# Attention scores as pairs of 64-row matmuls on the two halves of TensorE's rows

## The edit

Each head's keys are now stored once: their first 288 on partitions 0 to 63, their last 288 on partitions 64 to 127, high parts in the first half of a row of the buffer and low parts in the second. The queries are stored on both halves, high parts in one buffer and low parts in another, `q_lo`, which replaces `k_lo`. A unit's scores are six matmuls of 64 rows in place of four of 128 rows: for each of the three products (high by high, low by high, high by low) one on rows 0 to 63 for the first bank and one on rows 64 to 127 for the second. The loads bring each half of the keys to its own partitions, 864 numbers a partition in place of 1152, and GpSimd's split works on the narrower keys and on all 128 partitions of the queries.

```diff
--- before.py
+++ after.py
@@ -81,7 +81,7 @@
     sem = lambda name: program.enter_context(nc.semaphore(name))
 
     raw, split = heads
-    k_lo = sb("k_lo", [P, 6, S], F32R)
+    q_lo = sb("q_lo", [P, 6, S], F32R)
     v_main = sb("v_main", [P, 3, KM, P])
 
 
@@ -134,17 +134,27 @@
     pt_flat = pt[:].rearrange("p a b c -> p (a b c)")
     scaled = pt_flat[:, 0:2 * (S - 2 * P)].rearrange("p (a s) -> p a s", a=2)
     first_qk = pt_flat[:, 3 * P * (2 * KM + 2) - 4 * S:3 * P * (2 * KM + 2)].rearrange("p (a b s) -> p a b s", a=2, b=2)
-    first_q, first_k = first_qk[:, :, 0], first_qk[:, :, 1]
+    first_q, first_k = first_qk[:, :, 0], first_qk[:, :, 1, 0:HALF]
+
+    def head_cols(tensor, hd):
+
+        return tensor[:, hd].rearrange("p b s -> p (b s)")[:, 0:S + HALF]
+
+    def keys_high(hd):
+        return split[:, hd % 6, 1, 0:HALF]
+
+    def keys_low(hd):
+        return split[:, hd % 6, 1, HALF:S]
 
     def scores(n, rows):
         return psum[0:rows, 2 * (n % 3):2 * (n % 3) + 2, 0:HALF]
 
     def load_first_keys(engine, a, h):
-        engine.dma_start(first_k[D * h:D * h + D, a], qk[a, :, 1]).then_inc(first_k_in[a], 16)
+        engine.dma_start(first_k[D * h:D * h + D, a], qk[a, h, :, S:S + HALF]).then_inc(first_k_in[a], 16)
 
     def load_first_queries(engine, piece, h):
         engine.dma_start(first_q[D * h:D * h + D, :, QUERIES[piece]],
-                         qk[0:2, :, 0, QUERIES[piece]].rearrange("a d s -> d a s")).then_inc(first_q_in[piece], 16)
+                         qk[0:2, h, :, QUERIES[piece]].rearrange("a d s -> d a s")).then_inc(first_q_in[piece], 16)
 
     def halves(ap):
         return ap.rearrange("p (a b) -> p a b", a=2)
@@ -202,7 +212,7 @@
                 until(sp, split_ready, 2 * p + a - 3)
                 if p > 1:
                     for h in range(2):
-                        sp.dma_start(raw[D * h:D * h + D, a], qk[p * 2 + a]).then_inc(qk_in[a], 16)
+                        sp.dma_start(head_cols(raw, a)[D * h:D * h + D], qk[p * 2 + a, h]).then_inc(qk_in[a], 16)
                 if a == 0 and p > 2:
                     load_w1(p - 2)
 
@@ -228,7 +238,7 @@
                 load_first_queries(sp, piece, h)
         for a in range(2):
             for h in range(2):
-                sp.dma_start(raw[D * h:D * h + D, a], qk[2 + a]).then_inc(qk_in[a], 16)
+                sp.dma_start(head_cols(raw, a)[D * h:D * h + D], qk[2 + a, h]).then_inc(qk_in[a], 16)
         sp.wait_ge(zero_ready, 1)
         load(0)
         load_w1(0)
@@ -257,13 +267,13 @@
         pool.wait_ge(tau_ready, 1)
         pool.wait_ge(first_q_in[2], 32)
         pool.wait_ge(first_q_split[1], 1)
-        nc.gpsimd.tensor_tensor(scaled[D:P], first_q[D:P, :, QUERIES[2]],
-                                q_scale[D:P].unsqueeze(2).broadcast_to([D, 2, S - 2 * P]), ALU.mult
+        nc.gpsimd.tensor_tensor(scaled[:], first_q[:, :, QUERIES[2]],
+                                q_scale[:].unsqueeze(2).broadcast_to([P, 2, S - 2 * P]), ALU.mult
                                 ).then_inc(rest_scaled, 1)
         pool.wait_ge(rest_scaled, 1)
         pool.wait_ge(first_q_hi, 3)
-        low = split[D:P, 0:2, 0, QUERIES[2]]
-        nc.gpsimd.tensor_tensor(low, scaled[D:P], low.bitcast(F32), ALU.subtract).then_inc(first_q_split[2], 1)
+        nc.gpsimd.tensor_tensor(q_lo[:, 0:2, QUERIES[2]], scaled[:], split[:, 0:2, 0, QUERIES[2]].bitcast(F32),
+                                ALU.subtract).then_inc(first_q_split[2], 1)
         pool.wait_ge(first_q_split[2], 1)
 
         def work(p):
@@ -280,17 +290,17 @@
 
                 if p > 2:
                     until(pool, s_ready, UNITS * (p - 2) - 1 + a)
-                hi, q_in, k_in = split[:, hd % 6], raw[:, a, 0], raw[:, a, 1]
+                hi, q_in, k_in = split[:, hd % 6], raw[:, a, 0], raw[:, a, 1, 0:HALF]
                 nc.gpsimd.tensor_tensor(q_in, q_in, q_scale[:].broadcast_to([P, S]), ALU.mult).then_inc(part_done, 1)
                 until(pool, part_done, parts + 1)
-                nc.gpsimd.tensor_tensor(hi, raw[:, a], one[:].unsqueeze(2).broadcast_to([P, 2, S]),
-                                        ALU.mult).then_inc(part_done, 1)
+                nc.gpsimd.tensor_tensor(head_cols(split, hd % 6), head_cols(raw, a),
+                                        one[:].broadcast_to([P, S + HALF]), ALU.mult).then_inc(part_done, 1)
                 until(pool, part_done, parts + 2)
-                nc.gpsimd.tensor_tensor(k_lo[:, hd % 6], k_in, hi[:, 1].bitcast(F32),
-                                        ALU.subtract).then_inc(part_done, 1)
+                nc.gpsimd.tensor_tensor(keys_low(hd), k_in, keys_high(hd).bitcast(F32), ALU.subtract
+                                        ).then_inc(part_done, 1)
                 until(pool, part_done, parts + 3)
-                nc.gpsimd.tensor_tensor(hi[D:P, 0], q_in[D:P], hi[D:P, 0].bitcast(F32),
-                                        ALU.subtract).then_inc(split_ready, 1)
+                nc.gpsimd.tensor_tensor(q_lo[:, hd % 6], q_in, hi[:, 0].bitcast(F32), ALU.subtract
+                                        ).then_inc(split_ready, 1)
 
         def w1_low(c):
             until(pool, w1_hi_done, c + 1)
@@ -332,11 +342,13 @@
 
             until(pe, probs_done, n - 2)
             hd, rows = (2 * pair + a) % 6, slice(Q_START[b], Q_START[b] + Q_ROWS[b])
-            for h in range(2):
-                out = psum[0:Q_ROWS[b], 2 * (n % 3) + h, 0:HALF]
-                cols = slice(h * HALF, (h + 1) * HALF)
-                nc.tensor.matmul(out, split[:, hd, 0, rows], split[:, hd, 1, cols], start=True, stop=False)
-                mm = nc.tensor.matmul(out, split[:, hd, 0, rows], k_lo[:, hd, cols], start=False, stop=True)
+            products = [(split[:, hd, 0, rows], keys_high(hd)), (q_lo[:, hd, rows], keys_high(hd)),
+                        (split[:, hd, 0, rows], keys_low(hd))]
+            for i, (queries, keys) in enumerate(products):
+                for h in range(2):
+                    part = slice(D * h, D * h + D)
+                    mm = nc.tensor.matmul(psum[0:Q_ROWS[b], 2 * (n % 3) + h, 0:HALF], queries[part], keys[part],
+                                          start=(i == 0), stop=(i == 2))
             mm.then_inc(s_ready, 1)
 
         def transpose_main(m, a):
@@ -473,7 +485,7 @@
 
         def first_keys_high(a):
             act.wait_ge(first_k_in[a], 32)
-            nc.scalar.copy(split[:, a, 1], first_k[:, a]).then_inc(first_k_hi, 1)
+            nc.scalar.copy(keys_high(a), first_k[:, a]).then_inc(first_k_hi, 1)
 
         def first_queries_high(piece):
             act.wait_ge(first_q_in[piece], 32)
@@ -562,16 +574,15 @@
 
         def first_keys_low(a):
             dve.wait_ge(first_k_hi, a + 1)
-            nc.vector.tensor_tensor(k_lo[:, a], first_k[:, a], split[:, a, 1].bitcast(F32),
+            nc.vector.tensor_tensor(keys_low(a), first_k[:, a], keys_high(a).bitcast(F32),
                                     ALU.subtract).then_inc(first_k_split, 1)
 
         def first_queries_low(piece):
 
-            low = split[D:P, 0:2, 0, QUERIES[piece]]
             dve.wait_ge(first_q_hi, piece + 1)
-            nc.vector.scalar_tensor_tensor(out=low, in0=first_q[D:P, :, QUERIES[piece]], scalar=q_scale[D:P],
-                                           in1=low.bitcast(F32), op0=ALU.mult, op1=ALU.subtract
-                                           ).then_inc(first_q_split[piece], 1)
+            nc.vector.scalar_tensor_tensor(out=q_lo[:, 0:2, QUERIES[piece]], in0=first_q[:, :, QUERIES[piece]],
+                                           scalar=q_scale[:], in1=split[:, 0:2, 0, QUERIES[piece]].bitcast(F32),
+                                           op0=ALU.mult, op1=ALU.subtract).then_inc(first_q_split[piece], 1)
 
         first_keys_low(0)
         first_queries_low(0)
@@ -1317,7 +1328,7 @@
     queries = q.reshape(heads, S, D).transpose(0, 2, 1)
     keys = keys.reshape(heads, S, D).transpose(0, 2, 1)
     values = {
-        "qk": np.stack([queries, keys], axis=2),
+        "qk": np.stack([np.concatenate([queries, keys[:, :, h * HALF:(h + 1) * HALF]], axis=2) for h in range(2)], axis=1),
         "v": v.reshape(PAIRS, 2, S, D).transpose(0, 2, 1, 3).reshape(PAIRS, S, P),
         "tau": np.broadcast_to(np.asarray(tau), (P, 1)),
         "w1": moe_w_ch1.reshape(DB, P, 4, DM).transpose(0, 2, 1, 3).reshape(PAIRS, P, DM),
```

## The program it belongs to

```python
# q, k, v: (4, 8, 576, 64) float32; tau = 0.02
scores = (q @ k.transpose(0, 1, 3, 2)) / sqrt(64)
thresh = scores.max(-1, keepdims=True) - tau
scores = where(scores >= thresh, scores, -1e9)
attn = exp(scores - scores.max(-1, keepdims=True))
attn = attn / (attn.sum(-1, keepdims=True) + 1e-9)
x = (attn @ v)                       # heads joined: (4, 576, 512)
u = x + (x.transpose(0, 2, 1) @ U @ V).transpose(0, 2, 1)      # U: 576 x 32
y = u + maximum(u @ w_ch1, 0) @ w_ch2                          # 512 -> 2048 -> 512
gate = sigmoid(causal depthwise convolution of y, 5 taps)
out = (gate * (y @ w_val)) @ w_out
```

## Where the time went without the edit

| | value |
|---|---|
| median of 3 runs | 823.09 us (822.61 to 823.88) |
| span of the profiled execution | 820.7 us |
| PE busy | 814.5 us (99%), 6922 matmuls |
| PE weight loads busy | 773.2 us (94%) |
| VectorE busy | 438.5 us (53%) |
| ScalarE busy | 396.2 us (48%) |
| GpSimd busy | 401.7 us (49%) |
| chain that ended last | PE 96% |
| score matmuls, busy | 103.7 us (by the high part of k) and 89.5 us (by the low part) |

### Profiler output for the unedited kernel

One profiled execution on the slowest core, in us unless ns is written; L12 is line 12 of the kernel. 1 busy time (PEld: TensorE's weight loads), 2 busy tenths in 40 slices (PEclk: granted clock), 3 DMA queues, 4 the chain that ended last, 5 costly groups with the idle time before them and its releaser, 6 DMA issues.

```text
span 820.7 us, 17555 instructions
## 1 busy us (share of the span) xinstructions
PE 814.5 (99%) x6922; PEld 773.2 (94%) x6922; DVE 438.5 (53%) x994; ACT 396.2 (48%) x1020; POOL 401.7 (49%) x294
## 2 busy tenths in 40 slices
PE   8999999999999999999999999999999999999998
PEld 7899888989889899999999999999999999998987
DVE  7999999999999864423232322413224123366231
ACT  7999999999999843212111211212212112334232
POOL 5999877888775100190470831905509248057000
PEclk9999999999999999999999999999999999999999
DMA  6454444334432022000000000000000103122221
GB/s 168 114 131 117 116 100 116 99 87 110 105 87 69 15 74 82 26 1 31 1 30 1 1 30 1 1 30 2 30 1 1 56 14 94 59 84 96 82 81 65
DMA packets 28768, 49.37 MB, mean 60 GB/s; under 512 B 5456, under 2 KB 15248, under 8 KB 28688
## 3 DMA queue, kind: packets, MB, share of 16 engines
q1 hardware_dynamic: 25648, 43.18, 19.8%
q10 hardware_dynamic: 3040, 5.08, 1.7%
HBM read 38.81 MB, written 8.85 MB: 58 GB/s over the span
## 4 chain that ended last, share of the span: by engine, by line
PE 96%; POOL 2%; DVE 1%; DMA 0%; issue 0%; SPq 0%; ACT 0%; POOLq 0%; ACTq 0%
PE psum L181 11%; PE psum L833 8%; PE psum L832 8%; PE psum L834 8%; PE psum L819 8%; PE psum L817 8%; PE psum L818 8%; PE psum L338 7%; PE psum L349 7%; PE psum L339 5%; PE psum L1121 2%; PE psum L1122 2%; PE psum L1123 2%; PE psum L1138 2%; PE psum L1139 2%; PE psum L1140 2%
## 5 line engine op out<-in xcount | busy, mean ns | idle before, releaser
L965 DVE SCALAR_TENSOR_TENSOR h_lo<-psum,h_hi 128x288 fp32r<-128x288 f32 x128 | 58.6, 458 | 243.0 <-ACT h_hi L886 243.0
L886 ACT ACTIVATE h_hi<-psum 128x288 fp32r<-128x288 f32 x128 | 52.7, 412 | 254.5 <-PE psum L819 253.8
L819 PE MATMUL psum<-u_split,w_lo 128*128 128x288 f32 x508 | 150.4, 296 | 0.0
L817 PE MATMUL psum<-u_split,w_hi 128*128 128x288 f32 x508 | 150.2, 296 | 0.0
L818 PE MATMUL psum<-u_split,w_hi 128*128 128x288 f32 x508 | 150.0, 295 | 0.0
L1039 POOL TENSOR_TENSOR conv<-x_t,cw 128x576 f32<-128x576 f32 x14 | 16.1, 1153 | 241.0 <-DVE x_t L973 240.4
L584 DVE TENSOR_REDUCE neg_max<-psum 128x1 f32<-128x576 f32 (+1 forms) x160 | 119.2, 745 | 20.2 <-PE psum L339 20.2
L593 DVE SCALAR_TENSOR_TENSOR probs<-psum,thresh,exp_scores 128x576 f32<-128x576 f32 (+1 forms) x160 | 129.3, 808 | 0.0
L435 ACT ACTIVATE exp_scores<-psum,neg_max 128x576 f32<-128x576 f32 (+1 forms) x160 | 118.3, 739 | 0.0
L338 PE MATMUL psum<-qk_split 128*128 128x288 f32 (+1 forms) x320 | 103.7, 339 | 1.2 <-DVE probs L593 0.4
L817 PEld LDWEIGHTS psum<-u_split,w_hi 128*128 128x128 f32 x508 | 95.6, 188 | 0.7
(11 more groups left out here) (135 smaller groups left out, 1917.7 us busy)
## 6 DMA issues: line engine op xcount, KB each, us to landing
qk_raw<-in_qk SPq DMA_DIRECT2D x60, 288.0 KB, 4.3
out<-o_sb ACTq DMA_DIRECT2D x17, 256.0 KB, 2.0
v_main<-in_v SPq DMA_DIRECT2D x16, 256.0 KB, 4.5
w_stage<-in_w SPq DMA_DIRECT2D x16, 256.0 KB, 2.8
conv<-in_w SPq DMA_DIRECT2D x16, 256.0 KB, 2.6
conv_dram<-conv SPq DMA_DIRECT2D x7, 576.0 KB, 2.8
gates<-conv_dram SPq DMA_DIRECT2D x7, 576.0 KB, 3.7
w_val_stage<-in_w_val SPq DMA_DIRECT2D x4, 256.0 KB, 3.1
```

The lines of the kernel that those rows point to most:

```text
L817: nc.tensor.matmul(out, w1_hi[:, cols], u_hi[:, half, d], start=(d == 0), stop=False)
L819: mm = nc.tensor.matmul(out, w1_lo[:, cols], u_hi[:, half, d], start=False, stop=(d == DB - 1))
```

## Timing with the edit

The edit cost 1.4% of the run time.

| | before | after |
|---|---|---|
| median | 823.11 us (4 runs) | 834.56 us (4 runs, 834.48 to 834.75) |
| ratio | | 1.0138, 95% interval 1.0124 to 1.0153 |
| span of the profiled execution | 820.7 us | 833.0 us |
| last block of the attention's result written (VectorE) starts | 294.3 us | 306.5 us |

The changed kernel is slower by 11.5 us, and the whole of it arises in the attention: its last result comes 12.2 us later, the spans differ by 12.3 us.

The account below looks back on a forecast made before the run. TensorE, busy all 40.00 us of a window, was taken to bound the attention; 24 to 41 us for shape changes less 21 us saved lose 3 to 20 us, taken as 12 us: 835 us, range 811 to 860 us.

Parts of the forecast that it names:

- The pair of tiles: In the attention's scores, two 64-row tiles side by side: six matmuls cost three slots, saving 0.13 us a unit, 21 us.
- The change of tile shape: Around both units' scores on TensorE, three more shape changes a step at 0.10 to 0.17 us each: 24 to 41 us.
- The sum: In the attention, 24 to 41 us for shape changes less 21 us saved: 3 to 20 us lost, taken as 12.
- What lay off the path: GpSimd's shorter splits and smaller loads lie off the path; first keys may come some tenths of a us earlier.
- The other side: In the attention, tiles overlap and row-shape changes drain nothing: some 10 us gained, 813 us; faster by over 0.2%, chance 0.33.
- a cap, ScalarE at 95%: In the attention, ScalarE, busy 38.07 us of 40.00, limits the shrinking step: at most 5% of 290 us gained.
- tiles that don't overlap: In the attention's scores, two more slots a unit add 43 us before any change of shape, about 880 us.

## Review

### Why the prediction was right

**The pair of tiles.** The prediction took six matmuls of 64 rows for three slots of 0.13 us, if the tiles run side by side. They do: with all six on one tile the kernel took 896.7 us in place of 834.56 us, 62.1 us for three slots in 160 units, 0.129 us each. So the change does take one slot of four off each unit's scores, 160 * 0.129 = 20.7 us; the forecast had 21 us. In the trace a unit's third pair starts 0.13 to 0.14 us behind its second.

**The change of tile shape.** This is the main cause of the slowdown. The kernel before has two changes of shape a step, into the 64-column products with v and out of them; the changed one has five. The prediction set three more changes at 0.10 to 0.17 us each; the upper end is the weight loads' standstill of 0.17 us at the two old ones, the lower end had no row of its own. A small matmul ahead of every unit's scores in the kernel before cost 28.0 us more on 64 rows than on 128 rows (864.32 against 836.36 us), which is three changes in each of 80 steps, 0.117 us each. A second estimate is 0.122 us: putting both units' scores next to each other saves the changed kernel two changes a step and the kernel before none, and it cost 18.1 and 37.6 us. In the first 300 us of the trace the unexplained standstills of the weight loads of scores, transposes and products with v rose from 95 to 269, and from 16.1 to 46.5 us. The standstill of 0.17 us is longer than the price, perhaps because without a change the next load would have waited for a part of it too; no run separates this. The Trainium skill's page TensorEngine Tiling (Array Packing), section Key Properties, says that changing the tiling mode, not just the tile, drains the engine; by that the trace agrees, as far as a standstill at each change goes, and 0.117 us is what one change cost here. The page gives no duration.

**The sum.** 28.0 us for the changes less 20.7 us for the slots is 7.3 us; with the slot priced by the kernel that leaves out one product (815.98 us, 18.6 us below the changed one) it is 9.4 us. Measured are 11.5 us, 2 to 4 us more. The traces show where the rest arises. The distances between starts, averaged over the 67 to 75 steps from 20 to 285 us of which each trace has all that is needed, differ between the changed kernel and the one before as follows: 0.04 us less from each unit's first score matmul to its transposes, 0.05 us more from the second group of transposes to the products with v, and 0.20 us more from the first group through the tails to the next scores. With the small rest that makes 0.16 us a step, 12.9 us in 80 steps, near the 12.2 us by which the attention's last result came later. Read by borders, with a slot of 0.13 us saved, going from scores into transposes costs 0.09 us ahead of the first transpose and 0.05 us behind it, 0.14 us together, and going from the tails into scores 0.15 us. The small matmuls' borders cost 0.09 and 0.11 us into the full-array scores and 0.17 us out of the tails. So the small matmul was too cheap a stand-in for the border into the transposes, by about 0.04 us in each of 160 units, some 6 us, less 1 to 2 us for the border out of the tails, which it priced too high; that covers the gap.

The forecast of 12 us came from the middle of a range of 3 to 20 us, 24 to 41 us for the changes less 21 us for the slots. The mechanism was right; that the number hit within half a microsecond is in part luck, since the middle of the range had no row behind it.

**What lay off the path.** The lighter splits on GpSimd (busy 25.09 in place of 32.52 us in a 40 us window) and the smaller loads changed nothing that can be seen at the end: VectorE's operations kept their 745 ns and 809 ns, and the scores began only 0.2 us earlier. The whole difference arises in the attention, whose last result came 12.2 us later, while the spans differ by 12.3 us.

**The other side.** The forecast's way to a faster kernel was that a change between row shapes would drain nothing. That premise is what the small matmuls refuted. It also named a cap, ScalarE at 95%. The nearest run is the changed kernel with one of the three products left out: it saved 0.116 us a unit, nearly the whole slot, and took 815.98 us, with VectorE and ScalarE at 97% and TensorE still busy for 39.90 of 40 us. So the cap is near there, but no run reached it. For tiles that don't overlap the forecast said about 880 us; by its own terms two more slots a unit give 823 + 43 = 866 us, and its three changes a step, 24 to 41 us, bring that to 890 to 907 us. With all six matmuls on one tile the kernel took 896.7 us.

**What of my own expectations fell.** I thought that issuing the three products of one tile before the three of the other would undo the overlap; it took 835.63 us, 1.1 us more than the changed kernel. And neither attempt to save changes beat the kernel before: with both units' scores adjacent the changed kernel took 852.64 us, and with six transposes as 64-row pairs 860.95 us. Both took away the time of scores that had hidden a copy by ScalarE out of the bank that the next transposes need. A version with such transposes and the products with v between, so that the copy is hidden again, was not tried: the results of those products would lie in a bank that the copy reads at the same time. Whether 64-row tiles can win here with other banks stays open.

### What to carry to other kernels

Splitting a 64-deep contraction onto both halves of TensorE's rows gave the full factor of two here over the same matmuls on one half, but count the borders between tile shapes before building it: one border cost 0.117 us on average, nearly a 288-column slot of 0.13 us, so between two borders nearly two slots must be saved before anything is gained. The kernel before had already filled all 128 rows by stacking high and low parts, so the change saved only one matmul in four per unit, and each unit got 1.5 new borders. And when work is moved together to save borders, look at which copy it was hiding.

### What was not expected of the hardware

- The two row tiles don't wait for each other's earlier matmuls. With three products of rows 0 to 63 issued ahead of three of rows 64 to 127, the trace shows them in pairs and the kernel took 835.63 us against 834.56 us. The Trainium skill's page TensorE: Matmul & The Clock Gate, section The mechanism, says of tiles that "MATMULs are pc-monotone in start AND end — strict FIFO, no reordering". By that rule the overlap would have been mostly lost and the kernel would have moved toward the 896.7 us of the single tile; the trace does not agree with it.
- A matmul of 16 columns on all 128 rows cost 0.08 us, 13.6 us in 160 units, two thirds of a matmul of 288 columns (0.129 us). The next matmul starts 0.11 us after it, as after a transpose that moves 128 columns; both load 128 columns of weights, which is the likely reason, not tested alone.
- Twelve transposes of 64 rows, 64 columns moved in each, into two banks took 0.36 us, 0.03 us each, where a transpose of 128 rows follows the one before after 0.11 us: pairs save there too, 0.06 us for the two halves against 0.11 us.
